# Last attention steps of a fused kernel: logits and row blocks placed behind the last products with V, the last mixing unit and last gate on VectorE, the last division one slot earlier

## What was changed

Five edits. The schedule holds no logits or row blocks in the last slots until place B of slot 74, behind the products with V of step 71. The last mixing unit goes to VectorE, in three operations instead of GpSimd's three and ScalarE's two, and the "k" and "r" products of the last block wait for it by a semaphore of its own. The last gate is one product on VectorE that reads PSUM, in place of ScalarE's eviction and GpSimd's product. The division of step 71 is issued at the end of slot 72 on ScalarE and GpSimd, not in slot 73. The fillers behind the last products with V (`keep_clock(3)`) are gone.

```diff
@@ -165,6 +165,9 @@
                 return False
             return all(squared.get((at, y), k) < k for y in range(packed(at, FC)[1]))
         if kind in "lg":
+            if NSTEPS <= k < NSTEPS + LAG - 1 or k == NSTEPS + LAG - 1 and place == "A":
+                return False
             i = at if kind == "l" else x
             return all(scaled.get((i, y), k) < k for y in range(packed(i, DC)[1]))
         return True
@@ -238,6 +241,10 @@
 MIX_ORDER = [u for at in sorted(MIX_AT) for u in MIX_AT[at]]
 MIX_PLACE = {u: n for n, u in enumerate(MIX_ORDER)}
+LAST_UNIT = MIX_ORDER[-1]
+LAST_GATE = max(j for j, (kind, _, _) in enumerate(JOBS) if kind == "v")
+assert LAST_UNIT == (NBLK - 1, DC - 1)
 def last_job(kinds, i):
@@ -415,6 +422,7 @@
         job_done, job_out = sem("job_done"), sem("job_out")
         dx_done, mt_done, mix_done, ksq_done, sig_done, x1_done = sem("dx_done"), sem("mt_done"), sem("mix_done"), sem("ksq_done"), sem("sig_done"), sem("x1_done")
         w_in = [sem(f"w_in{i}") for i in range(WSLOTS)]
+        last_mix = sem("last_mix")
         w_ready, init_out = sem("w_ready"), sem("init_out")
         route, route_pe, ex_done, fields_done = sem("route"), sem("route_pe"), sem("ex_done"), sem("fields_done")
         gathered = [sem(f"gathered{u}") for u in range(UNROLL)]
@@ -603,7 +611,7 @@
                         squares(j)
                     if JOBS[j][0] == "r":
                         halve(j)
-                    if JOBS[j][0] == "v":
+                    if JOBS[j][0] == "v" and j != LAST_GATE:
                         gate(j)
             for k in range(NSLOTS):
@@ -611,17 +619,19 @@
                     subtract(k - 1)
                 products(k, "C")
                 products(k, "A1")
-                if 0 <= k - 2 < NSTEPS:
+                if 0 <= k - 2 < NSTEPS - 1:
                     divide(k - 2)
                 products(k, "A2")
                 products(k, "A3")
-                for n, u in enumerate(MIX_AT.get(k, [])):
-                    if n < 2:
-                        difference(*u)
-                for n, u in enumerate(MIX_AT.get(k, [])):
+                if k == NSTEPS:
+                    divide(NSTEPS - 1)
+                here = [u for u in MIX_AT.get(k, []) if u != LAST_UNIT]
+                for u in here[:2]:
+                    difference(*u)
+                for n, u in enumerate(here):
                     add_mix(*u)
-                    if n + 2 < len(MIX_AT[k]):
-                        difference(*MIX_AT[k][n + 2])
+                    if n + 2 < len(here):
+                        difference(*here[n + 2])
                 products(k, "B")
@@ -774,7 +784,8 @@
             def job_evicts(k, place):
                 for j in EVICT.get((k, place), []):
-                    job_evict(j)
+                    if j != LAST_GATE:
+                        job_evict(j)
             for j in range(len(KQ_FIRST) // 2):
                 job_evict(j)
@@ -799,12 +810,15 @@
                 job_evicts(k, "A3")
                 if 0 < k <= NSTEPS:
                     denominators(k - 1)
-                if 0 <= k - 2 < NSTEPS:
+                if 0 <= k - 2 < NSTEPS - 1:
                     divide(k - 2)
                 if 0 <= k - LAG < NSTEPS:
                     outputs_out(k - LAG)
+                if k == NSTEPS:
+                    divide(NSTEPS - 1)
                 for u in MIX_AT.get(k, []):
-                    mix_terms(*u)
+                    if u != LAST_UNIT:
+                        mix_terms(*u)
                 job_evicts(k, "B")
@@ -909,6 +923,40 @@
                         signs(k - 1)
                     reciprocals(k - 2)
+            def last_unit(i, c):
+                u = MIX_PLACE[i, c]
+                b = BLOCKS[i][0]
+                dve.wait_ge(small_in, 4 * 16)
+                wait(dve, o_ready, steps_of(i, c) + 1)
+                wait(dve, mt_done, 2 * (u - 1))
+                for t0, at, n in runs_of(i):
+                    last = nc.vector.tensor_tensor(DX[:, u % 2, at:at + n], XT[:, b % 2, c, 1 + t0:1 + t0 + n], XT[:, b % 2, c, t0:t0 + n], ALU.subtract)
+                last.then_inc(last_mix, 1)
+                dve.wait_ge(last_mix, 1)
+                for w in range(2):
+                    wait(dve, job_done, last_job("kr"[w], i - 2) + 1)
+                    for t0, at, n in runs_of(i):
+                        last = nc.vector.scalar_tensor_tensor(XM[:, i % 2, w, c, at:at + n], DX[:, u % 2, at:at + n], mu[:, w, c:c + 1],
+                                                              XT[:, b % 2, c, t0:t0 + n], ALU.mult, ALU.add)
+                    last.then_inc(last_mix, 1)
+            def last_gate(j):
+                _, i, _ = JOBS[j]
+                ds = slices_of(JOBS[j])
+                n = BLOCKS[i][2]
+                wait(dve, sig_done, count_to("r", last_job("r", i)))
+                wait(dve, job_out, j)
+                wait(dve, job_done, j + 1)
+                got = PM[j % 2][:, 0:len(ds) * n].rearrange("p (f x) -> p f x", x=n)
+                for t0, at, m in runs_of(i):
+                    last = nc.vector.tensor_tensor(X1T[:, ds[0]:ds[-1] + 1, t0:t0 + m], got[:, :, at:at + m], SG[:, ds[0]:ds[-1] + 1, at:at + m], ALU.mult)
+                last.then_inc(job_out, 1)
+            last_unit(*LAST_UNIT)
+            last_gate(LAST_GATE)
             count = [0]
@@ -1125,7 +1173,11 @@
                         if kind == "v":
                             wait(pe, ksq_done, count_to("k", last_job("k", at)))
                         else:
-                            wait(pe, mix_done, 2 * MIX_PLACE[at, DC - 1] + 1 + "kr".index(kind))
+                            if at < NBLK - 1:
+                                wait(pe, mix_done, 2 * MIX_PLACE[at, DC - 1] + 1 + "kr".index(kind))
+                            else:
+                                wait(pe, mix_done, 2 * MIX_PLACE[at, DC - 2] + 1 + "kr".index(kind))
+                                wait(pe, last_mix, 2 + "kr".index(kind))
                         if at == 0:
                             pe.wait_ge(weights_in, 3 * 16)
                     y = part if kind != "v" else part // 2
@@ -1143,7 +1195,9 @@
                         last.then_inc(job_done, 1)
                 else:
                     i = at if kind == "l" else x
-                    wait(pe, x1_done, count_to("v", last_job("v", i)))
+                    wait(pe, x1_done, count_to("v", last_job("v", i)) - (last_job("v", i) == LAST_GATE))
+                    if last_job("v", i) == LAST_GATE:
+                        wait(pe, job_out, LAST_GATE + 1)
                     if kind == "g":
                         f = at % CH
                         for d in range(DC):
@@ -1192,8 +1246,6 @@
                     idle(k, "A")
                 if 0 <= k - LAG < NSTEPS:
                     with_v(k - LAG)
-                if k - LAG == NSTEPS - 1:
-                    keep_clock(3)
                 job_parts(k, "B")
                 if k + 1 < NSTEPS:
                     idle(k, "B")
```

## The program it belongs to

```python
# attention, per head: keep the 32 largest scores of each row
scores = scale * np.matmul(q, k.transpose(0, 1, 3, 2))
kth = np.partition(scores, -top_k, axis=-1)[..., -top_k:-top_k + 1]
scores = np.where(scores >= kth, scores, -1000000000.0)
attn = np.exp(scores - max); attn = attn / (sum + 1e-09)
x = attn @ v
# mixing with the token before
xk = mu_k * x + (1.0 - mu_k) * x_prev
xr = mu_r * x + (1.0 - mu_r) * x_prev
k = np.maximum(xk @ w_k, 0.0)
x1 = sigmoid(xr @ w_r) * (k * k @ w_v)
# routing and experts
logits = x1 @ w_gate; local_gate = sigmoid(x1 @ w_local)
# token s keeps the expert of s-1 where local_gate >= 0.5, else takes argmax(logits)
out[b, s] = p[e] * (np.maximum(x1[b, s] @ w1[e], 0.0) @ w2[e])
```

## Where the time went without the edit

| what | value |
|---|---|
| measured, median of 3 runs | 1146.52 us (1144.27 to 1148.09) |
| profiled execution, its own time | 1143.94 us |
| profiled execution, span | 1142.1 us |
| PE busy | 1073.8 us (94%) |
| DVE (VectorE) busy | 800.3 us (70%) |
| ACT (ScalarE) busy | 604.1 us (53%) |
| POOL (GpSimd) busy | 514.0 us (45%) |
| last top-32 round and signs on VectorE end | 722.7 us into the span |
| turned weights of step 70 copied by ScalarE | 729.66 to 730.79 |
| turned weights of step 71 (the last) copied | 737.91 to 739.02 |
| products with V of step 71 | 739.08 to 740.47 |
| first "k" product of the last block | 743.63 |
| last "v" product ends | 769.89 |
| routing | 773.39 to about 805 |
| first tile's gathered rows there | about 809 |

### One profiled run, no edit

One profiled execution on the slowest core, in us unless ns is written; L12 is line 12 of the kernel. 1 busy time (PEld: TensorE's weight loads), 2 busy tenths in 40 slices (PEclk: granted clock), 3 DMA queues, 4 the chain that ended last, 5 costly groups with the idle time before them and its releaser, 6 DMA issues.

```text
span 1142.1 us, 23255 instructions
## 1 busy us (share of the span) xinstructions
PE 1073.8 (94%) x8622; PEld 905.6 (79%) x8623; DVE 800.3 (70%) x1697; ACT 604.1 (53%) x1187; POOL 514.0 (45%) x621
## 2 busy tenths in 40 slices
PE   5889999999999999999999999897999999999996
PEld 3878999888889888888999888794677777777774
DVE  5999999999999999999999999307222222222221
ACT  3677887778778777778787777610011111111110
POOL 1436666666666666556666665522211211111111
PEclk9889999999999999999999999896799999999998
DMA  6830000110110020100000000091141814411110
GB/s 143 257 75 18 12 1 9 42 36 22 36 23 15 22 56 6 31 2 15 2 15 2 15 8 9 19 403 49 47 177 38 318 39 171 182 49 37 36 37 6
DMA packets 81689, 70.91 MB, mean 62 GB/s; under 512 B 61935, under 2 KB 61935, under 8 KB 81586
## 3 DMA queue, kind: packets, MB, share of 16 engines
q1 hardware_dynamic: 77586, 58.26, 16.3%
q0 software_dynamic: 4000, 11.28, 2.9%
HBM read 60.08 MB, written 11.27 MB: 62 GB/s over the span
## 4 chain that ended last, share of the span: by engine, by line
DVE 43%; PE 39%; issue 7%; SPq 4%; ACT 3%; POOL 2%; DMA 1%; POOLq 0%; DVEq 0%; ACTq 0%
DVE BIG L892 20%; DVE BIG L883 20%; PE SIX L1270 14%; PE PM L1277 11%; PE PM L1140 3%; PE SIX L1277 2%; PE PM L1137 2%; SPq L463 1%; PE PM L1172 1%; SPq L462 1%; PE SIX L1255 1%; PE SIX L1099 1%; DVE NB L869 1%; PE SIX L1084 1%; PE SIX L1069 1%
## 5 line engine op out<-in xcount | busy, mean ns | idle before, releaser
L883 DVE MAX8 BIG<-BIG 128x8 f32<-128x576 f32 x576 | 404.3, 743 | 12.6 <-ACT BIG L696 12.6
L892 DVE MATCH_REPLACE8 BIG<-BIG 128x576 f32<-128x576 f32 x432 | 316.6, 738 | 0.0
L1140 PE MATMUL PM<-XM,WMIX 128*128 128x128 f32 (+3 forms) x1824 | 229.9, 280 | 9.9 <-ACT KSQ L755 7.3
L1140 PEld LDWEIGHTS PM<-XM,WMIX 128*128 128x128 f32 x1824 | 216.3, 192 | 19.0 <-ACT KSQ L755 9.3
L1018 DVE TENSOR_SCALAR WMIX<-SIX 128x512 f32<-128x512 f32 x22 | 15.2, 692 | 231.6 <-PE SIX L1270 231.6
L544 POOL TENSOR_TENSOR P<-BIG,P 128x576 f32<-128x576 f32 x96 | 133.9, 1416 | 71.7 <-ACT P L684 71.5
L1137 PE MATMUL PM<-KSQ,WMIX 128*128 128x128 f32 (+3 forms) x1216 | 149.9, 279 | 3.3 <-ACT SG L759 1.8
L1137 PEld LDWEIGHTS PM<-KSQ,WMIX 128*128 128x128 f32 x1216 | 143.2, 192 | 7.3 <-issue 3.4
L1277 PE MATMUL PM<-BIG,WMIX 128*128 x288 | 126.6, 592 | 0.0
L657 POOL DMA_INDIRECT out<-WMIX,RT x25 | 25.1, 1002 | 194.2 <-ACT WMIX L835 179.9
L1099 PE MATMUL SIX<-BIG 128*64 128x128 f32 (+1 forms) x1600 | 97.2, 271 | 6.6 <-ACT BIG L702 6.6
(11 more groups left out here) (139 smaller groups left out, 1414.2 us busy)
## 6 DMA issues: line engine op xcount, KB each, us to landing
BIG<-in_moe_w SPq DMA_DIRECT2D x16, 2048.0 KB, 13.3
x_rows<-XROW SPq DMA_DIRECT2D x24, 192.0 KB, 2.1
BIG<-in_k SPq DMA_DIRECT2D x32, 128.0 KB, 2.4
BIG<-in_q SPq DMA_DIRECT2D x32, 128.0 KB, 2.5
BIG<-in_v SPq DMA_DIRECT2D x32, 128.0 KB, 2.4
WMIX<-in_moe_w_k SPq DMA_DIRECT2D x1, 2048.0 KB, 8.9
WMIX<-in_moe_w_v SPq DMA_DIRECT2D x1, 2048.0 KB, 13.3
WMIX<-in_moe_w_r SPq DMA_DIRECT2D x1, 1024.0 KB, 10.8
```

What stands on the lines that cost most here:

```text
L883: nc.vector.max(TOP[:, n % 2, t, 8 * r:8 * r + 8], src[:, t, :]).then_inc(top, 1)
L892: nc.vector.match_replace(WK[:, t, :], TOP[:, n % 2, t, 8 * r:8 * r + 8], src[:, t, :], NEG).then_inc(top, 1)
L1140: last = nc.tensor.matmul(o, (wk if kind == "k" else wr)[:, c, f * 128:(f + 1) * 128], XM[:, at % 2, "kr".index(kind), c, 0:n], start=(c = ...
```

## Timing with the edit

Change in run time: -0.45%.

| | before | after |
|---|---|---|
| median of 9 runs each | 1146.37 us (1144.25 to 1149.93) | 1141.22 us (1138.39 to 1144.09) |
| ratio to before | | 0.9955, 95% interval 0.9942 to 0.9968 |
| profiled execution, its own time | 1143.94 us | 1142.68 us |
| profiled execution, span | 1142.1 us | 1140.9 us |

The kernel is 5.2 us faster (3.7 to 6.6 us by the interval).

The account below looks back on a forecast made before the run. No engine full: a serial chain bounds the 30 us before the routing. Cuts of 2.6 us and 1.1 us sum to 3.7 us at best; less 0.9 us for the clock, 2.8 us: 1143.7 us, between 1141.0 and 1147.2.

Parts of the forecast that it names:

- The chain of hand-offs it followed: Between last top-32 round and routing, 30 us: attention steps, mixing and projections follow one another; every cut cuts the time.
- First products with V start 1.85 us earlier: Step 70's products with V, begun at 732.70 behind logits and a row block, can start near 730.85.
- The end of the last products with V at about 738.2 us: Step 71's products with V end at about 738.2 at full clock, against near 740.4 before.
- The "k" products start 2.6 us earlier: Last block: mixing hides below logits and two row blocks (2.6 us); k products start near 741.0 instead of 743.63.
- The last gate saves 1.1 us: Before the last logits: one VectorE product of 0.5 us replaces a copy (0.49 us) and GpSimd product (0.99 us).
- The earlier division gets it out of the way: ScalarE reached the last division only at 733.30, behind two evictions; it moves and is out of the way.
- The clock takes 0.9 us off the gain: TensorE gaps may return the clock one stretch later; 1 to 2 us go back, 0.9 us taken off.

Follow-up runs that it names:

- before's third trace: The kernel before, unchanged, profiled once more for a third draw of the clock; 1146.11 us, one execution.
- its second: The kernel before, unchanged, profiled once more for another draw of the clock; 1147.69 us, one execution.

## Afterwards

### Why the prediction was right in its main path, low in its size and wrong on the clock

The prediction was 1143.7 us, between 1141.0 and 1147.2; the kernel took 1141.22 us, at the lower edge. It had 0.58 on "within 0.3%" and 0.35 on the gain over 0.3% that came (0.45%, interval 0.32 to 0.58%). The chain of hand-offs it followed is the one that shortened. Its sum and its step on the clock were off in size: it forecast 2.8 us, about half of the 5.2 us measured, and that the time fell inside the stated range at all owes something to the width of that range.

**The main cause.** The logits and row blocks no longer stand ahead of the last two products with V. Each engine issues in order, so ahead of those products they held up TensorE by their own length and ScalarE by their evictions, although no attention step needs them. What this is worth depends on where the granted clock fell to 0.50. From VectorE's last signs (the maximum of the last top 32, negated and scaled) to step 71's products with V it took 14.11 us before and 13.16 us after where the clock stayed full: 0.95 us. Where it fell just behind the turning of step 70 it took 16.20 to 16.52 us against 14.65 us, 1.55 to 1.87 us, and where it fell at that turning 17.67 us against 15.16 us, 2.5 us (one to three traces stand behind each of these figures). VectorE's part is the second cause, 1.29 us whatever the clock did in the attention steps: 0.55 us for the last mixing unit and 0.74 us for the last gate. So the placement is the larger part wherever the clock fell, and VectorE's part is the larger one where it stayed full, as it did in both traces of the changed kernel.

The times agree with two parts and can't rank them. The placement alone, in the kernel before and with the fillers behind step 71 removed, took 1143.72 us (ratio to before 0.9984), and VectorE's part alone 1143.94 us (0.9982). With the logits and row blocks put back in the changed kernel it took 1146.37 us (0.9995, interval 0.9974 to 1.0016); its one trace still had the stretch from the signs to the routing 2.15 us shorter than before's, so the time lost more than the trace shows.

The Trainium skill, "Perfetto Trace Analysis", Per-engine timelines, says that VectorE, ScalarE and GpSimd take their instructions strictly first in, first out. The trace agrees: in the kernel before with its gaps filled, the last turned weights were ready at 733.60 us, and a row block's eviction of 0.57 us still ran at 734.35 us, ahead of the copy (734.82 us) that TensorE was waiting for.

**First products with V start 1.85 us earlier: right for the draw it was read from.** From the last signs to step 70's products it was 10.14 us before and 8.28 after, 1.86 us. The logits ran at half clock in that trace of before (2.39 us). At full clock the displaced work is shorter, and the same start moved from 8.75 to 8.28 us only.

**The end of the last products with V at about 738.2 us: too late by 1.1 us.** They ended 14.55 us behind the signs, which is 737.1 us on before's time line. The forecast took 2.2 us off before's 740.4; between the two profiles it was 3.4 us, since before's had the clock at 0.50 through step 70's products and part of the turning of step 71 and after's had not.

**The "k" products start 2.6 us earlier: between the draws.** The stretch from the last signs to them shrank by 1.5 us (18.66 to 17.16) where the clock stayed full, and by 3.1 us (22.23 to 19.16) where it fell at the turning of step 70. Between the two profiles it was 3.91 us, as after's had full clock and before's had not. Of this, the last mixing unit on VectorE is 0.55 us: from step 71's products to the "k" products it took 4.00 us, not 4.55. As forecast, the mixing was no longer what they waited for: the first row block's eviction ended at 742.84 us where they began at 742.90. That is a price of the new place. With VectorE's unit and neither fillers nor logits there it took 3.48 us, so the moved work gives back 0.52 us.

**The last gate saves 1.1 us: mis-sized, it was 0.74.** From the first "k" product to the routing it took 29.76 us before and 29.03 after. I had the product right (0.56 us measured, 0.5 expected), but compared durations where hand-offs count: VectorE began about 0.13 us behind the last "v" product, where ScalarE had taken 0.04, and the logits began 0.26 us behind VectorE's end, where they had begun 0.10 behind GpSimd's. In one of before's three traces the clock fell behind this wait of 1.70 us: the logits took 2.13 us instead of 1.50, and the stretch 30.39 us. None of the six traces with the gate on VectorE shows that.

**The earlier division gets it out of the way: no effect.** Once the evictions have left slot 73, ScalarE comes to the division in time from either place. With it back in slot 73 it ran at 731.02 us, and the turning that reads it began at 734.00; the kernel took 1141.82 us.

**The clock takes 0.9 us off the gain: this step failed.** I expected the gaps that the change opens to keep TensorE at half clock longer. In its two traces the changed kernel had full clock, though with the division back the clock fell; before itself had full clock once in three. Where it came, the fall came at the turning of step 70 or just behind it, which both kernels reach by the same path, so nothing here shows that the change brings it about. And the new order suffers less from it: a fall at the turning cost before 3.57 us (22.23 against 18.66) and the changed order 2.00 us (19.16 against 17.16). The granted clock was at 0.50 for 10.2 us in that trace of before, logits and row blocks included, and for 6.8 us in that of the changed order, where the logits and rows ran after the clock was back. So the clock belonged on the side of the gain: 2.3 us with the gate at full clock, 3.8 us at the earliest fall.

**What stays open.** The stretches give 2.3 to 3.8 us by the clock, and 4.6 us for a full draw against a late fall. The first timing gave 5.2 us (at least 3.7), the second 3.3 (0.9953 to 0.9990). Part of the difference is in before: its first nine executions had a median of 1146.37 us, and 31, 15 and 13 later ones 1145.49, 1145.58 and 1145.01 us. Sorted by the mean granted clock of the whole execution, the later executions of before and all of the changed kernel lie 3.4 us apart at 0.968 to 0.971 (medians 1144.47 us of 35 and 1141.09 us of 7) and 3.8 us apart at 0.963 to 0.967 (1147.03 us of 19 and 1143.24 us of 9). The mean holds this stretch's own fall too, so the sorting is coarse, but it fits the stretches: the first 5.2 us is best read as 3 to 4 us of the change and the rest as the draw of those executions. How often each draw comes in either kernel wasn't measured, and the last signs alone lay anywhere between 721.7 and 727.5 us in these traces, more than the whole effect.

### What to carry to other kernels

Where a pipelined loop drains, look for work whose result is not needed by the chain that is still running, and move it behind the chain's last step into the place of idle time or fillers: ahead of that step it costs the chain its own length on one engine and its evictions on another. Size a change of engine by start-to-start times with both hand-offs, not by the busy times of the operations. With effects of a few microseconds in a millisecond, measure stretches from a common event in several traces, sorted by the granted clock, before a difference of two profiles is read as the change's.

### What the runs showed of the hardware that was not expected

The clock of one stretch of the same program differs from run to run. In before's three traces the products with V of step 70 took 2.40, 1.39 and 2.40 us, and the eight transposes ahead of them 1.06, 1.06 and 1.94 us. The granted clock reads 0.50 in the slow stretches and 1.00 in the others, the levels 1.2 and 2.4 GHz. The windows view of before's third trace, and the like stretch of its second:

```profile
729.00:731.00 2.00, 1.64 (x8) 1.68 (x9) 0.00 (x0) 0.26 (x2) 1.73 (x2) 0.50 0.03 8
```

```profile
733.00:735.00 2.00, 1.65 (x18) 1.68 (x18) 0.00 (x0) 0.69 (x3) 1.72 (x2) 1.00 0.03 8
```

TensorE had idled for 1.40 us and for about 1.87 us ahead of both, alike to 0.02 us. The Trainium skill, "TensorE: Matmul & The Clock Gate", Part 1: The HAM clock gate, says of a kernel's start that the same kernel meets a different number of slow products from run to run. The traces show the like in the middle of a kernel, with 2.40 against 1.39 us at one place. With fillers in these gaps the two traces taken had full clock; two traces can't show that it is always so.

A VectorE operation on 192 elements a partition was slower in the mixing than elsewhere. The difference took 0.71 us while GpSimd made its own of the same length (740.69 to 741.20 us), and each of the two scaled sums 0.53 us, against 0.35 us for a difference and 0.36 us for the same kind of scaled operation on 192 elements in the routing, on 96 partitions. Which of the operands' places or the neighbour's work causes it wasn't tried.
